# Transposes by 64 rows in two row tiles, in an attention followed by two layers of experts

**Trace summary.** One profiled execution on the slowest core, in us unless ns is written; L12 is line 12 of the kernel. 1 busy time (PEld: TensorE's weight loads), 2 busy tenths in 40 slices (PEclk: granted clock), 3 DMA queues, 4 the chain that ended last, 5 costly groups with the idle time before them and its releaser, 6 DMA issues.

```text
span 840.1 us, 16502 instructions
## 1 busy us (share of the span) xinstructions
PE 767.4 (91%) x5039; PEld 628.7 (75%) x5040; DVE 495.9 (59%) x946; ACT 347.9 (41%) x466; POOL 209.2 (25%) x241
## 2 busy tenths in 40 slices
PE   4679898999999999999999988999999999999994
PEld 3468677788778777777777877868888888888873
DVE  6667757626875896878988684851334433455200
ACT  3355545434244462534544435012445444456211
POOL 1565574420111111211111110001232231232211
PEclk9889789866999999999999999889999999999997
DMA  9989522272681464444646260331444641652110
GB/s 175 194 157 217 124 68 81 67 269 104 214 346 47 147 228 137 140 136 148 225 157 225 84 195 27 125 114 39 147 138 135 237 144 44 219 203 77 37 38 16
DMA packets 101286, 118.15 MB, mean 141 GB/s; under 512 B 63231, under 2 KB 67839, under 8 KB 101120
## 3 DMA queue, kind: packets, MB, share of 16 engines
q1 hardware_dynamic: 90256, 88.22, 36.3%
q0 software_dynamic: 7200, 22.55, 7.7%
q10 hardware_dynamic: 3792, 6.87, 2.2%
HBM read 100.58 MB, written 18.09 MB: 141 GB/s over the span
## 4 chain that ended last, share of the span: by engine, by line
PE 66%; issue 2%; DVE 2%; DMA 1%; ACT 1%; POOLq 0%; ACTq 0%; DVEq 0%
PE psum L1215 19%; PE psum L1187 18%; PE psum L1220 9%; PE psum L1193 9%; PE psum L1202 5%; PE psum L1173 3%; PE psum L1115 1%; DMA x_in<-x_rows,src_list 1%; PE psum L1235 1%; PE psum L1151 0%; ACT y_sb L616 0%; DVE psum L940 0%; POOLq L118 0%; ACT hid_hi L638 0%; PE psum L1264 0%
## 5 line engine op out<-in xcount | busy, mean ns | idle before, releaser
L781 DVE TENSOR_TENSOR w_lo<-staged,w_hi 128x1024 f32 (+1 forms) x128 | 148.2, 1219 | 34.7 <-issue 24.9
L1215 PE MATMUL psum<-w_hi,hid_hi 128*128 128x512 f32 x352 | 142.8, 406 | 6.0 <-ACT y_sb L616 3.7
L1187 PE MATMUL psum<-w_hi,x_hi 128*128 128x512 f32 x352 | 143.9, 409 | 1.6 <-ACT x_hi L622 1.6
L638 ACT ACTIVATE hid_hi<-psum 128x1024 fp32r<-128x1024 f32 x44 | 45.2, 1027 | 233.5 <-PE psum L1202 233.5
L1187 PE MATMUL psum<-w_lo,x_hi 128*128 128x512 f32 x352 | 140.3, 399 | 0.0
L1215 PE MATMUL psum<-w_lo,hid_hi 128*128 128x512 f32 x352 | 138.5, 394 | 0.0
L929 DVE TENSOR_TENSOR hid_lo<-psum,hid_hi 128x1024 fp32r<-128x1024 f32 x44 | 53.7, 1220 | 143.2 <-ACT hid_hi L638 143.2
L593 ACT ACTIVATE w_hi<-staged 128x1024 f32 (+1 forms) x128 | 124.6, 1052 | 4.3 <-issue 4.3
L940 DVE CUSTOM_DVE_ANT_0 psum<-y_sb,wg 128x512 f32<-128x512 f32 x168 | 109.8, 724 | 0.0
L1193 PE MATMUL psum<-w_hi,x_lo 128*128 128x512 f32 x352 | 89.2, 395 | 0.0
L1220 PE MATMUL psum<-w_hi,hid_lo 128*128 128x512 f32 x352 | 87.1, 389 | 0.0
(11 more groups left out here) (180 smaller groups left out, 1007.9 us busy)
## 6 DMA issues: line engine op xcount, KB each, us to landing
staged<-in_moe_w SPq DMA_DIRECT2D x128, 512.0 KB, 5.1
y_rows<-y_sb POOLq DMA_DIRECT2D x22, 256.0 KB, 5.4
v<-in_v SPq DMA_DIRECT2D x8, 576.0 KB
x_rows<-x_out ACTq DMA_DIRECT2D x18, 256.0 KB, 3.7
q_raw<-in_q SPq DMA_DIRECT2D x16, 256.0 KB, 5.1
k_raw<-in_k SPq DMA_DIRECT2D x16, 256.0 KB, 4.8
v_win<-in_v SPq DMA_DIRECT2D x28, 140.0 KB
wg<-in_w_gate_t ACTq DMA_DIRECT2D x1, 2048.0 KB, 10.1
```

What stands on the lines that cost most here:

```text
L638: a.activation(hid_hi[:, :, :].rearrange("p (c k) n -> p c (k n)", c=2), psum[:, 2:4, :], ACT.Copy).then_inc(hT_hi, 1)
L781: w.tensor_tensor(w_lo[:, at], staged[:, c * PIECE:(c + 1) * PIECE], w_hi[:, at].bitcast(F32), ALU.subtract).then_inc(lo_done[half], 1)
L1187: m.matmul(psum[:, c, :], x_hi[:, i, :], wt[:, o:o + 512], start=(i == 0 and wt is w_hi), stop=False)
L1215: m.matmul(psum[:, 5, :], hid_hi[:, i, :], wt[:, o:o + DM], start=(i == 0 and wt is w_hi), stop=False)
```

**Timings so far.**

| what | value |
|---|---|
| time, median of 3 runs | 841.0 us (839.32 to 843.5) |
| the profiled execution: its time, its span | 841.8 us, 840.1 us |
| PE (TensorE matmul) busy | 767.4 us, 91% |
| PEld (TensorE weight load) busy | 628.7 us, 75% |
| DVE (VectorE) busy | 495.9 us, 59% |
| ACT (ScalarE) busy | 347.9 us, 41% |
| POOL (GpSimd) busy | 209.2 us, 25% |
| mean granted TensorE clock | 0.943 |

**Computes.**

```python
# q, k, v: (4, 8, 576, 64) float32
def sm_attn(qq, kk, vv):
    s = scale * np.matmul(qq, kk.transpose(0, 1, 3, 2))
    s = s - np.max(s, axis=-1, keepdims=True)
    a = np.exp(s)
    a = a / (np.sum(a, axis=-1, keepdims=True) + 1e-09)
    return np.matmul(a, vv)
q_d, k_d, v_d = (means of q, k, v over 4 neighbouring positions)
out_up = np.repeat(sm_attn(q_d, k_d, v_d), 4, axis=2)
mask = np.abs(pos[:, None] - pos[None, :]) < 4
out_local = (the same attention over all positions, masked to that band)
x = (out_up + out_local), as 2304 tokens x 512
# layer 1: argmax of x @ w_gate chooses one of 8 experts; relu(x @ w1[e]) @ w2[e],
#          times the gate's softmax and the sigmoid of an output gate (w1: 512x1024)
# layer 2: the same with other weights, without the output gate
```

**Modification.** Each transpose of 128 rows becomes two of 64 rows: rows 0 to 63 in one row tile of TensorE, written to bank 4, and rows 64 to 127 in the other, written to bank 5. This holds for q, for k and for the local probabilities; pooled probabilities, output rows and everything in the experts stay. Bank 4 now holds q and k of a tile's first 64 tokens, and bank 5 those of the other 64, so each of the two copies of a tile reads both banks; one semaphore tells that q and k are turned, where there were two. The layout of the transposed local probabilities in SBUF goes from head by 128 queries to half by head by 64 queries.

```diff
-        probT = [buf[0:KS, :].rearrange("p (h n) -> p h n", h=H) for buf in turned]
+        probT = [buf[0:KS, :].rearrange("p (x h n) -> p x h n", x=SUBS, h=H) for buf in turned]
...
             def tile_out(t):
-                act.wait_ge(turned_q, t + 1)
+                act.wait_ge(turned_k, t + 1)
                 if t >= QT:
                     act.wait_ge(scored, order.place(("local", t - QT)) + 1)
                     act.wait_ge(pooled, 2 * (t - QT) + 2)
-                a.activation(qT[:, :, t % QT * P:(t % QT + 1) * P], psum[:, tr, :].rearrange("p (a n) -> p a n", a=HP),
-                             ACT.Copy).then_inc(q_ev, 1)
-                act.wait_ge(turned_k, t + 1)
-                a.activation(kT[:, :, BAND + t * P:BAND + (t + 1) * P],
-                             psum[:, tr + 1, :].rearrange("p (a n) -> p a n", a=HP), ACT.Copy).then_inc(k_ev, 1)
+                for at, out, done in ((0, qT[:, :, t % QT * P:(t % QT + 1) * P], q_ev),
+                                      (HP * QS, kT[:, :, BAND + t * P:BAND + (t + 1) * P], k_ev)):
+                    a.activation(out.rearrange("p a (x n) -> p x a n", x=SUBS),
+                                 psum[:, tr:tr + SUBS, at:at + HP * QS].rearrange("p x (a n) -> p x a n", a=HP),
+                                 ACT.Copy).then_inc(done, 1)
...
                 if order.unit(k, "local"):
-                    a.activation(probT[k % 2][:, :, :].rearrange("p (s a) n -> p s (a n)", s=2),
+                    a.activation(probT[k % 2][:, :, :, :].rearrange("p x h n -> p x (h n)"),
                                  psum[0:KS, tr:tr + 2, :], ACT.Copy).then_inc(bank_read, 1)
...
             def turn_tile(t):
                 banks_free(order.bank_use["tile", t])
                 pe.wait_ge(qk_in[t % RAW], qk_loads(t))
-                for bank, raw, done in ((tr, q_raw, turned_q), (tr + 1, k_raw, turned_k)):
+                for at, raw in ((0, q_raw), (HP * QS, k_raw)):
                     for i in range(HP):
-                        ins = m.transpose(psum[:, bank, i * P:(i + 1) * P], raw[:, t % RAW, i * P:(i + 1) * P],
-                                          ident[:, :])
-                    ins.then_inc(done, 1)
+                        for half in range(SUBS):
+                            rows = slice(half * QS, (half + 1) * QS)
+                            ins = m.transpose(psum[:, tr + half, at + i * QS:at + (i + 1) * QS],
+                                              raw[rows, t % RAW, i * P:(i + 1) * P], ident[rows, rows])
+                ins.then_inc(turned_k, 1)
...
                 for h in range(H):
-                    ins = m.transpose(psum[0:KS, tr + h // HP, h % HP * P:(h % HP + 1) * P], prob[k % 3][:, h, 0:KS],
-                                      ident[:, :])
+                    for half in range(SUBS):
+                        rows = slice(half * QS, (half + 1) * QS)
+                        ins = m.transpose(psum[0:KS, tr + half, h * QS:(h + 1) * QS], prob[k % 3][rows, h, 0:KS],
+                                          ident[rows, rows])
                 ins.then_inc(bank_full, 1)
...
                             ins = m.matmul(psum[s * D:(s + 1) * D, ps_o, c0:c0 + QS],
                                            v_win[:, i % WINDOWS, half, h * D:(h + 1) * D],
-                                           probT[k % 2][:, s * HP + pair, half * QS:(half + 1) * QS], start=True, stop=True)
+                                           probT[k % 2][:, half, s * HP + pair, :], start=True, stop=True)
```

More of the change, by code:

```diff
@@ L237, in attention_moe @@
         tr, ps_o, ps_x = 4, 6, 7
-        (consts, tok_table, wg_in, v4_in, turned_q, turned_k, q_ev, k_ev, pooled, v_part, v_pooled, scored, s_read, shifted_in,
+        (consts, tok_table, wg_in, v4_in, turned_k, q_ev, k_ev, pooled, v_part, v_pooled, scored, s_read, shifted_in,
          s_exp, s_inv, s_norm, bank_full, bank_read, pv, out_read, x_ev, x_tr, x_copy,
          l_mm, l_copy, cleared, zeroed, ident_done, band_done) = [sem(n) for n in (
-             "consts tok_table wg_in v4_in turned_q turned_k q_ev k_ev pooled v_part v_pooled scored s_read shifted_in "
+             "consts tok_table wg_in v4_in turned_k q_ev k_ev pooled v_part v_pooled scored s_read shifted_in "
              "s_exp s_inv s_norm bank_full bank_read pv out_read x_ev x_tr x_copy "
```

**After the run.** Run time went up by 2.9%.

The changed kernel takes 867.5 us (median of 4 runs, 858.35 to 868.76) beside 841.15 us of the kernel before: ratio 1.0288, 95% interval 1.0212 to 1.0364. It is slower by about 26 us, where 2 us less had been forecast.

The account below looks back on a forecast made before the run. It took the VectorE, GpSimd and ScalarE cycle to bound the mixed stretch, and the two banks with ScalarE's kT eviction the earlier one. Savings on the path of about 2 us of 841 gave 839.0 us, between 834.0 and 844.0.

Parts of the forecast that it names:

- A short transpose is cheaper: Attention before the experts: sixteen 64-row transposes take 0.4 to 0.55 us against 0.87 for eight, saving 0.3 to 0.45 a unit.
- VectorE, GpSimd and ScalarE set the cycle, so a shorter transpose only lengthens TensorE's wait: Mixed stretch of the attention: units start 7.53 us apart, TensorE's transposes idle 0.83 us for GpSimd; savings there stay hidden.
- In tiles of q and k the saving is given back by ScalarE's wait for both: Earlier stretch: ScalarE waits for both q and k, so first transpose to last eviction stays as it was; no saving.
- Saving of 2 us on the path of early local units and the last one: About six early local units save 6 x 0.4 = 2.4 us, under half a microsecond behind the last; sum about 2 us.
- The strongest other side: Lower clock in more attention, or small weight loads not overlapping: 13 interleaved tiles cost 0.45 us more each, 847 us; slower 0.12.

**Why the prediction was wrong.**

The main cause of the slowdown is TensorE's clock. By transposing 64 rows at a time in two row tiles, the change takes TensorE work out of a stretch of the attention in which TensorE already waits for the softmax, and the chip then grants it 1.2 GHz instead of 2.4 through most of that stretch (0.50 to 0.51 from 36 to 120 us, 0.50 from 150 us on). At 1.2 GHz TensorE bounds the slots: a period of one local and one pooled unit takes 10.35 us instead of 7.53, and the experts start 22.4 us late. With each short transpose of the local probabilities issued twice, and nothing else put back, the kernel took 839.3 us where it took 859.7 with each issued once, and the granted clock of the mixed stretch (120 to 180 us, where local and pooled units alternate with no tiles of q and k between them) went from 0.50 back to 0.95 and 0.85.

The loss comes less from the fall of the clock than from its lasting. The kernel before falls to 1.2 GHz in the mixed stretch too (at about 158 us) and is back at 2.4 by 161 us; the changed kernel falls at about 136 us and stays there until about 221 us, although TensorE is busy for 64.00 of the 64 us from 140 to 204. The runs show that more TensorE work in each local unit brings the clock back. Which property of that work it answers to, and why a TensorE without idle time stays at the low clock, they leave open.

Point by point:

- *A short transpose is cheaper.* Right: sixteen issued in 0.57 us at the high clock, a little above the 0.4 to 0.55 forecast; the long eight took 0.87.
- *VectorE, GpSimd and ScalarE set the cycle, so a shorter transpose only lengthens TensorE's wait.* This is the step that failed. At 2.4 GHz it holds: the wait grew from 0.83 to 1.22 us and the slots kept 7.5 us. But the longer wait was taken as free, with the clock as before. After such slots the trace shows the clock fall at about 136 us, and it does not rise again before the attention is over. With the clock halved, the cycle that sets the slot is TensorE's own, 10.35 us.
- *In tiles of q and k the saving is given back by ScalarE's wait for both.* Nearly right: with the tiles alone changed the kernel took 842.8 us, ratio 1.0069 to the kernel before, and with that wait alone in the kernel before, 835.5 us, ratio 1.0001. Nor did the tiles alone bring the low clock: it was 0.95 from 36 to 80 us, where the whole change has 0.50.
- *Saving of 2 us on the path of early local units and the last one.* No run shows it by itself: with 128-row transposes put back in front of the short ones (842.3 us) that saving is used up, and with transposes added ahead of the gate logits instead (849.1 us) the clock from 36 to 80 us stayed at 0.50.
- *The strongest other side.* It named a lower clock, but bundled it with weight loads that don't overlap and priced it as 0.45 us for each of 13 tiles, 847 us, where 867.5 was measured. That was the mis-sized term. The low clock takes 2.8 us from each mixed period, and each TensorE group in it doubles nearly: the product with v went from 1.15 to 1.98 us. The price should have been the sum of all TensorE groups of a slot at 1.2 GHz, compared with the 7.53 us of the softmax cycle. The trace of before had both the groups and their durations at the low clock, since its own clock was 0.83 and 0.80 in two of the stretches.

Two rivals fell. The two banks and the merged wait are not the cause, as they were all in the kernel that took 842.3 us with 128-row transposes put back ahead of the short ones. Nor is the 64-row form as such, by the run with each short transpose issued twice. With half of the 128-row local transposes left out of the kernel before, no loss clear of noise is shown: the clock fell in the one traced execution (0.72 and 0.59 in the mixed stretch, experts 9.5 us late, 863.0 us in all), but the two shortest of its four executions (846.6 and 851.3 us) come to 834 to 839 us without the one expert tile more that this kernel computed in the trace, where the kernel before took 838.6. Why so little was lost there, though it left out more TensorE time at the high clock (0.44 us a unit, against 0.30 by the 64-row form), stays open. So the missing work is shown as the reason for the low clock only where the rest has the 64-row form.

Of the 26.9 us between the two spans, 22.4 lie ahead of the experts. Behind them the chain shows a gather of tokens 2.9 us longer and the products after it 1.8 us longer; why the gather took longer was not tested.

**What to carry to other kernels.**

Before TensorE work is shortened in a stretch where TensorE waits for other engines, add up the TensorE groups of one period at 1.2 GHz: if that sum is above the period of the engines that now set the pace (10.35 against 7.53 us here), the shortening can cost far more than it can save. The sum tells what a lasting fall would cost, not whether one comes. Read the granted clock of each stretch beside the busy time, in the kernel before and after; here a TensorE that became busier (796.4 us after 767.4) when it was given less to do was at the low clock. Where the clock fell, issuing the shortened work twice is a quick test, and here it cost nothing against the kernel before (ratio 0.9966).

**What the runs showed of the hardware.**

A fully busy TensorE was not given its high clock back. With the 64-row form for the local probabilities alone, it was busy 60 of 60 us from 120 to 180 us, with no idle time by the profile, at 0.50 all along. In the changed kernel the clock fell at 136 us and then rose only behind the attention, in the dummy products of 128 rows and columns ahead of the experts (0.50 in 180 to 220 us, 0.93 in 220 to 260). It had come back once within the attention, also behind a busy TensorE:

```profile
112.00:116.00 4.00, 4.00 (x45) 3.74 (x48) 2.25 (x4) 1.35 (x4) 0.23 (x1) 0.50 0.29 92
116.00:120.00 4.00, 3.96 (x63) 3.08 (x63) 1.48 (x2) 1.73 (x3) 2.04 (x2) 0.64 0.21 48
120.00:124.00 4.00, 4.00 (x97) 3.54 (x98) 2.93 (x5) 2.17 (x5) 1.96 (x2) 1.00 0.19 70
```

What set the two cases apart, the runs do not show. The Trainium skill, page "TensorE: Matmul & The Clock Gate", section "Why this matters for your kernels", asks to keep TensorE continuously busy to get to the high clock, and to leave no long idle gaps between matmul bursts so as not to lose it. The trace shows that being without gaps was not enough here, so the measurement decides.

Transposes count for the clock. Nothing but transposes was added when the short ones were issued twice, and the clock of the mixed stretch rose from 0.50 to 0.95 and 0.85. The same page, section "Part 4: PE-mode transpose", says that the high clock does not engage for TensorE's transpose mode; the two runs differ from that, and they decide.
